# Earlier weight combinations, w_out split ahead of time, and each quad's first product moved forward

## The diff under test

Four things change together. (1) The combinations are started after four tiles of chunk 1 instead of six, their buffers lie elsewhere, the loads of the next attention groups come at other places of the queue, and the cast to the high part moves from GpSimd to ScalarE, one after each hidden tile 6 to 13 of chunk 1; the first quad's load no longer waits for the combinations' stores to have landed. (2) `w_out` is loaded and split during chunk 8 by GpSimd, stored, and loaded back in two parts after the last quad; `w_in` is loaded behind that. (3) On VectorE and ScalarE the "21" block goes ahead of "22" and "11", and the reciprocal and the input blocks of the next chunk are cut in two. (4) On TensorE a quad's first product stands directly behind the last product of the quad in front, followed by two down-projection parts together.

```diff
+NEXT_GROUPS = {2: 0, 4: 1}
+COMBOS_AT = {f: f - 6 for f in range(6, 14)}
...
-    STAGES, STAGE_TILES = 2, 6
+    STAGES, STAGE_TILES = 2, (4, 6)
...
+    def slot_of_quad(n):
+        return (n + 1) % WSLOTS
...
+    WO_LOAD = ALL_QUADS - QUADS + WSLOTS - 1
+    WO_STORES = {WO_LOAD + 2: GT // 2, WO_LOAD + 3: GT}
...
                 if use:
-                    sp.wait_ge(combos_made[i], use)
+                    sp.wait_ge(s_all, 2 * (q - STAGES) + 2)
...
             load_group(2, 2)
+            sp.wait_ge(plain_out, 6 * 16)
+            sp.wait_ge(ffn1_done, hidden_before(1) + STAGE_TILES[0])
+            load_stage(0)
             load_group(2, 3)
-            sp.wait_ge(plain_out, 6 * 16)
-            sp.wait_ge(ffn1_done, hidden_before(1) + STAGE_TILES)
-            load_stage(0)
+            sp.wait_ge(ffn1_done, hidden_before(1) + STAGE_TILES[1])
             load_stage(1)
-            load_group(3, 0)
             store_combos(0)
             load_stage(2)
-            load_group(3, 1)
             for q in range(1, QUADS):
+                if q in NEXT_GROUPS:
+                    load_group(3, NEXT_GROUPS[q])
                 store_combos(q)
                 if q + 2 < QUADS:
                     load_stage(q + 2)
+            sp.wait_ge(ffn1_done, hidden_before(1) + 2 * SEVEN)
+            load_quad(0)
             for i in range(STAGES):
                 sp.wait_ge(combos_out[i], 32 * (QUADS // STAGES))
-            sp.wait_ge(ffn1_done, hidden_before(1) + 2 * SEVEN)
-            load_quad(0)
+            sp.wait_ge(ffn1_done, hidden_before(2))
             load_quad(1)
-            sp.wait_ge(ffn1_done, hidden_before(2))
             load_quad(2)
...
                 load_quad(n)
+                if n == WO_LOAD:
+                    sp.wait_ge(block_lo, SEVEN * CHUNKS_BY_QUADS)
+                    sp.dma_start(stage_wo_raw[:, :, :], w_out.rearrange("(f p) n -> p f n", p=P)).then_inc(wo_raw_in, 16)
+                if n in WO_STORES:
+                    upto = WO_STORES[n]
+                    tiles = slice(upto - GT // 2, upto)
+                    sp.wait_ge(wo_split, upto)
+                    sp.dma_start(wo_dram[:, 0, tiles, :], stage_wo_hi[:, tiles, :].bitcast(F32)).then_inc(wo_out, 16)
+                    sp.dma_start(wo_dram[:, 1, tiles, :], stage_wo_lo[:, tiles, :].bitcast(F32)).then_inc(wo_out, 16)
+                    if upto == GT:
+                        sp.wait_ge(wo_out, 4 * 16)
+                        sp.dma_start(wi_raw[:, :, :], w_in.rearrange("(k p) n -> p k n", p=P)).then_inc(weights_in[-1], 16)
...
-            sp.dma_start(wo_raw[:, :, :], w_out.rearrange("(f p) n -> p f n", p=P)).then_inc(weights_in[-1], 16)
+            sp.dma_start(woh[:, :, :].bitcast(F32), wo_dram[:, 0, :, :]).then_inc(wo_in, 16)
+            sp.dma_start(wol[:, :, :].bitcast(F32), wo_dram[:, 1, :, :]).then_inc(wo_in, 16)
...
-                pool.wait_ge(s_all, 2 * q + 2)
-                nc.gpsimd.tensor_copy(s_hi[i][:, :, :], sums[:, :, :]).then_inc(s_cast, 1)
...
+            def cast_combos(q):
+                i, use = q % STAGES, q // STAGES
+                act.wait_ge(s_all, 2 * q + 2)
+                if use:
+                    act.wait_ge(combos_out[i], 32 * use)
+                nc.scalar.copy(s_hi[i][:, :, :], s_raw[i][:, :, :]).then_inc(s_cast, 1)
...
-            def quad(c, q, attend, score_next):
-                n = (c - FIRST_QUADS) * QUADS + q
-                pe.wait_ge(quad_in[n % WSLOTS], 16 * (n // WSLOTS + 1))
+            def first_product(n):
+                pe.wait_ge(quad_in[slot_of_quad(n)], 16 * (n // WSLOTS + 1))
                 if n == 0:
                     pe.wait_ge(hl_done, hidden_before(FIRST_QUADS))
                 else:
-                    pe.wait_ge(quad_lo, 4 * n - 1)
+                    pe.wait_ge(quad_lo, 4 * n - 3)
                 product(n, ps_run, A11, 0, True, p1_done)
-                downs(n, 0)
...
                 product(n, ps_five, S4, 6, False, p3_done)
+                if n + 1 < ALL_QUADS:
+                    first_product(n + 1)
                 downs(n, 3)
+                if n + 1 < ALL_QUADS:
+                    downs(n + 1, 0)
...
                     if q == QUADS - 1:
                         scale(c + 1)
-                        make_blocks(c + 1)
                         take_block(c + 1, 0)
...
-                quad_lo_of(n, 1, "22", sum_22)
-                quad_lo_of(n, 2, "11", sum_11)
-                quad_lo_of(n, 3, "21", ps_run)
+                quad_lo_of(n, 1, "21", ps_run)
+                quad_lo_of(n, 2, "22", sum_22)
+                quad_lo_of(n, 3, "11", sum_11)
...
                     if q == VAR_QUAD:
-                        scale_by_rstd(c + 1)
+                        invert(c + 1, 0)
+                    if q == QUADS - 1:
+                        make_blocks(c + 1, (0, 1))
                 dve.wait_ge(p3_done, n + 1)
                 nc.vector.tensor_tensor(sum_12, ps_five, snap_u, ALU.add).then_inc(last_added, 1)
                 if attend:
                     if pair is not None and pair + 1 == GP and score_next:
                         less_max(*after(c + 1, pair))
+                    if q == VAR_QUAD:
+                        invert(c + 1, 1)
                     if q == QUADS - 1:
+                        make_blocks(c + 1, (2, 3))
                         take_block(c + 1, 1)
```

More of the change, by code:

```diff
@@ L76, in build @@
     x2_dram = nc.dram_tensor("x2_scratch", (P, KC, T), F32, kind="Internal").ap()
+    wo_dram = nc.dram_tensor("wo_scratch", (P, 2, GT, D), F32, kind="Internal").ap()
     wq_dram = nc.dram_tensor("wq_scratch", (P, QUADS, 2, SEVEN, 2 * P), F32, kind="Internal").ap()
@@ L154, in build @@
     assert used[0] <= w1h_at + 2 * FT * W1_TILE
-    STAGES, STAGE_TILES = 2, 6
[L156 to L160, removed]
+    STAGES, STAGE_TILES = 2, (4, 6)
+    w1l_at = w1h_at + FT * W1_TILE
+    raw_at = (w1h_at, w1l_at + 2 * W1_TILE)
+    sums_at = (w1l_at, w1h_at + 4 * W1_TILE)
+    sums_hi_at = (w1h_at + 2 * W1_TILE, w1l_at + 4 * W1_TILE)
+    stage_raw = [at(f"stage_raw{i}", [2, KC * P], F32, raw_at[i]) for i in range(STAGES)]
+    s_raw = [at(f"s_raw{i}", [4, 2 * P], F32, sums_at[i]) for i in range(STAGES)]
+    s_lo = [at(f"s_lo{i}", [4, 2 * P], F32R, sums_at[i]) for i in range(STAGES)]
+    s_hi = [at(f"s_hi{i}", [4, 2 * P], F32R, sums_hi_at[i]) for i in range(STAGES)]
+    def slot_of_quad(n):
+        return (n + 1) % WSLOTS
     used[0] = w1h_at
@@ L164, in build @@
     assert used[0] <= w1h_at + (FT + 1) * W1_TILE
-    wo_raw = at("wo_raw", [GT, D], F32, used[0])
     wol = place("wol", [GT, D], F32R)
@@ L172, in build @@
     wih, wil, wi_raw = split_weight("wi", [KC, F2])
+    stage_wo_raw = at("stage_wo_raw", [GT, D], F32, rest_at)
+    stage_wo_lo = at("stage_wo_lo", [GT, D], F32R, rest_at)
+    stage_wo_hi = at("stage_wo_hi", [GT, D], F32R, rest_at + 4 * GT * D)
     y_raw = place("y_raw", [KC, S])
@@ L243, in build @@
     FIRST_QUADS = 2
-    BEFORE_QUADS = 3 * FT
     CHUNKS_BY_QUADS = NC - FIRST_QUADS
     ALL_QUADS = QUADS * CHUNKS_BY_QUADS
+    WO_LOAD = ALL_QUADS - QUADS + WSLOTS - 1
+    WO_STORES = {WO_LOAD + 2: GT // 2, WO_LOAD + 3: GT}
     TWO = (slice(0, 2), slice(2, 4))
@@ L301, in build @@
     first_in = [sem(f"first_in{i}") for i in range(GP - SLOTS)]
-    weights_in = [sem(f"weights_in{i}") for i in range(2 * F1 // D + 2)]
+    weights_in = [sem(f"weights_in{i}") for i in range(2 * F1 // D + 1)]
     gain_in, taps_in, ident_zero, ones_raw = sem("gain_in"), sem("taps_in"), sem("ident_zero"), sem("ones_raw")
@@ L319, in build @@
     s_one, s_two, s_all, s_cast = sem("s_one"), sem("s_two"), sem("s_all"), sem("s_cast")
+    wo_raw_in, wo_cast, wo_split, wo_out, wo_in = sem("wo_raw_in"), sem("wo_cast"), sem("wo_split"), sem("wo_out"), sem("wo_in")
     quad_in = [sem(f"quad_in{i}") for i in range(WSLOTS)]
@@ L338, in need @@
             eng.wait_ge(s, value)
-    W_IN, W_OUT, W_END = 2 * FT, 2 * FT + GT, 2 * FT + 2 * GT
+    W_IN, W_OUT = 2 * FT, 2 * FT + GT
     PER_LOAD = D // P
@@ L359, in piece @@
             return n, w2_raw[:, f, :], w2h[:, f, :], w2l[:, f, :]
[L360 to L366, removed]
+        k, half = divmod(p - W_IN, F2 // D)
+        cols = slice(half * D, (half + 1) * D)
+        return 2 * FT // PER_LOAD, wi_raw[:, k, cols], wih[:, k, cols], wil[:, k, cols]
     def split_hi(eng, copy, p):
@@ L376, in split_lo @@
         else:
-            pool.wait_ge(wh_act, turn_of(p) + 1 if p < W_IN else p + 1 - (W_OUT - W_IN))
+            pool.wait_ge(wh_act, turn_of(p) + 1)
         _, raw, hi, lo = piece(p)
@@ L460, in load_quad @@
                     sp.wait_ge(p3_done, n - WSLOTS + 1)
-                sp.dma_start(wq[n % WSLOTS][:, :, :, :].bitcast(F32), wq_dram[:, n % QUADS, :, :, :]).then_inc(quad_in[n % WSLOTS], 16)
+                sp.dma_start(wq[slot_of_quad(n)][:, :, :, :].bitcast(F32), wq_dram[:, n % QUADS, :, :, :]).then_inc(quad_in[slot_of_quad(n)], 16)
```

(65 more changed lines are left out.)

## The program it belongs to

```python
# attention inside chunks of 64, 8 heads of 64, 8 x 576 rows
attn = softmax(q_c @ k_c.T / 8);  x = attn @ v_c            # (8, 576, 512)
# first feed-forward network, d_model 512, hidden 2048
xn = (x - mean) / sqrt(var + 1e-6) * g_ln
x = x + relu(xn @ w_ch1) @ w_ch2
# second one, hidden 1024, a gate from a convolution of 3 taps
h = relu(x @ w_in)
gate = sigmoid(conv3(h, conv_w))
out = (h * gate) @ w_out
```

## Where the time went without the edit

| | before |
|---|---|
| median of 3 runs | 1305.49 us |
| the profiled execution's own time | 1307.29 us |
| its span in the profile | 1305.5 us |
| TensorE busy | 97% |
| VectorE, ScalarE, GpSimd busy | 61%, 35%, 10% |
| mean granted TensorE clock | 0.991 |
| chain that ended last | PE 85%, DVE 8%, POOL 3%, DMA 1% |

### One profiled run, no edit

How to read it: one execution, slowest core, us unless ns; L and a number is a source line. 1 busy time by engine, 2 the same in 40 slices (tenths; PEclk the granted TensorE clock), 3 DMA queues, 4 the chain that set the end, 5 groups by cost and what they waited for, 6 DMA issues and landing times.

```text
span 1305.5 us, 23809 instructions
## 1 busy us (share of the span) xinstructions
PE 1265.9 (97%) x9762; PEld 1136.8 (87%) x9762; DVE 793.7 (61%) x1357; ACT 460.6 (35%) x930; POOL 127.6 (10%) x121
## 2 busy tenths in 40 slices
PE   7999996799999999999999999999899999999999
PEld 7999885688888888888888888999799999989987
DVE  6666556457657567567666557226866756666661
ACT  4733221333334424334334333226533323323330
POOL 3900078000000000000000000042100000000000
PEclk9999998799999999999999999999999999999999
DMA  8216355665554654564554644543110101101001
GB/s 347 67 65 218 114 194 201 272 237 194 200 193 190 226 211 179 199 236 169 213 206 165 248 170 166 205 158 134 37 51 36 61 32 44 68 16 60 33 17 57
DMA packets 48076, 192.19 MB, mean 147 GB/s; under 512 B 3952, under 2 KB 10096, under 8 KB 40304
## 3 DMA queue, kind: packets, MB, share of 16 engines
q1 hardware_dynamic: 43232, 181.43, 37.3%
q10 hardware_dynamic: 4752, 9.44, 1.9%
HBM read 157.30 MB, written 33.55 MB: 146 GB/s over the span
## 4 chain that ended last, share of the span: by engine, by line
PE 85%; DVE 8%; POOL 3%; DMA 1%; issue 1%; ACT 1%; SPq 0%; DVEq 0%; POOLq 0%; ACTq 0%
PE ps L573 20%; PE ps L574 20%; PE ps L575 20%; PE ps L725 7%; PE ps L727 6%; PE ps L726 6%; PE ps L621 3%; DVE ln_sum L1295 1%; PE ps L611 1%; DVE xc L1302 1%; DVE conv L1498 1%; PE ps L587 1%; POOL s_lo L556 1%; DMA wq<-wq_scratch 1%; DVE y_second L1484 0%
## 5 line engine op out<-in xcount | busy, mean ns | idle before, releaser
L573 PE MATMUL ps<-hh,w2h 128*128 128x512 f32 (+1 forms) x528 | 196.5, 372 | 0.0
L574 PE MATMUL ps<-hl,w2h 128*128 128x512 f32 (+1 forms) x528 | 194.3, 368 | 0.0
L575 PE MATMUL ps<-hh,w2l 128*128 128x512 f32 (+1 forms) x528 | 192.6, 365 | 0.0
L725 PE MATMUL ps<-xnh,wq 128*128 128x256 f32 x448 | 127.3, 284 | 20.1 <-DMA wq<-wq_scratch 17.7
L726 PE MATMUL ps<-xnl,wq 128*128 128x256 f32 x448 | 127.0, 283 | 0.0
L727 PE MATMUL ps<-xnh,wq 128*128 128x256 f32 x448 | 126.9, 283 | 0.0
L1359 DVE TENSOR_TENSOR sum_sb<-ps,snap_sb 128x256 f32<-128x256 f32 x56 | 23.7, 424 | 162.4 <-PE ps L727 162.4
L573 PE MATMUL ps<-woh,gh 128*128 128x512 f32 x288 | 113.0, 392 | 2.3 <-DVE gl L1509 2.3
L575 PEld LDWEIGHTS ps<-hh,w2l 128*128 128x128 f32 x528 | 100.0, 189 | 17.1
L575 PE MATMUL ps<-woh,gl 128*128 128x512 f32 x288 | 113.0, 392 | 0.0
L574 PE MATMUL ps<-wol,gh 128*128 128x512 f32 x288 | 113.0, 392 | 0.0
(11 more groups left out here) (148 smaller groups left out, 3140.7 us busy)
## 6 DMA issues: line engine op xcount, KB each, us to landing
wq<-wq_scratch SPq DMA_DIRECT2D x56, 1792.0 KB, 6.7
qv_sb<-in_qv SPq DMA_DIRECT2D x34, 512.0 KB, 7.5
y_raw<-x_scratch SPq DMA_DIRECT2D x8, 1152.0 KB, 5.7
out<-o_sb SPq DMA_DIRECT2D x36, 256.0 KB, 2.0
k_sb<-in_kk SPq DMA_DIRECT2D x34, 256.0 KB, 7.7
w_raw<-in_w SPq DMA_DIRECT2D x8, 1024.0 KB, 11.8
x_scratch<-x_cur ACTq DMA_DIRECT2D x5, 1024.0 KB, 6.1
stage_raw<-in_w SPq DMA_DIRECT2D x16, 256.0 KB, 4.3
```

Source lines behind the costliest of these rows:

```text
L573: nc.tensor.matmul(o, wh, xh, start=first, stop=False)
L574: nc.tensor.matmul(o, wh, xl, start=False, stop=False)
L575: return nc.tensor.matmul(o, wl, xh, start=False, stop=last)
L725: nc.tensor.matmul(o, wh, xh, start=start and k == 0, stop=False, skip_group_check=True)
```

## On the chip

Change in run time: -1.5%.

| | before | after |
|---|---|---|
| median of 4 runs | 1305.72 us | 1287.28 us |
| ratio, 95% interval | | 0.9853 (0.9835 to 0.9871) |
| the profiled execution's own time | 1307.29 us | 1286.78 us |
| its span | 1305.5 us | 1285.0 us |
| TensorE, VectorE, ScalarE, GpSimd busy | 97, 61, 35, 10% | 98, 62, 36, 9% |

The kernel is 1.5% faster. The span can be cut at three marks: the first product of the first quad, the end of the last quad's products (where GpSimd's waiting memsets of `h_pad` start), and the end.

The account below looks back on a forecast made before the run. The prediction took TensorE to bound nearly the whole span, with gains only where it idles or runs at low clock. Terms 11 + 1 + 4 + 2 + 1 = 19 us gave 1286 us, range 1277 to 1297.

Parts of the forecast that it names:

- the start of the quads: Before the first quad: combinations end near 216, its load overlaps the last store and lands near 225; 11 us saved.
- The cast on ScalarE: Combinations in chunk 1: moving the cast doesn't shorten their cycle, since GpSimd waits for it before the low part.
- way to end slower: ScalarE late in relus or second block late at chunk edges; new waits of some 25 us, about 1312 us; slower 0.03.
- The third stage: Between 908 and 940: splitting of w_out moves into chunk 8, saving 4 of TensorE's 5.3 idle us.
- the chunk edges: Where S4 waits for VectorE's sums, 2.4 us lost: moving block making behind the sums saves perhaps 2 us.
- the two down-projection parts together: On TensorE in the quads: two downs together save perhaps 1 us.
- The low clock: Behind the first quad's wait: 3.6 us at half clock cost about 1.8 us, of which perhaps 1 us goes.

## Afterwards

### Why the prediction was right

It forecast 1286 us and 1287.3 was measured, by the causes below. Their microseconds are from one trace before and one after, 20.5 us apart; the medians are 18.4 us apart, since the execution traced before ran 1.6 us above its median and the one after 0.5 us below.

**The main cause, the start of the quads, 9.1 us.** The prediction said that the first quad's weights ended a serial chain of combinations on GpSimd, store and load, that the loads no longer held behind attention groups and the earlier start would close a gap in it, and that load and last store would overlap: combinations ending near 216, load landing near 225, 11 us. They ended at 218.1 and landed at 227.3. That the queue's order is the larger part is shown: the kernel before with a single attention load moved behind four combinations took 1299.6 us, 7.3 us less, and started the quads 7.1 us earlier. The 11 us were 2 too many: the wait fell by 13.2 us, but the change also put another attention load late, behind the store of the second combination. That made a new wait of 3.1 us in chunk 1, with 3.4 us at half clock behind it (about 1.7 us more), and TensorE arrived 4.2 us later. The prediction had seen loads freed from waiting behind attention groups, not the attention load now waiting behind them. With that load back at its place the combinations ended at 215.2 and the kernel took 1283.4 us. The place alone did not make the wait: with the load left there and only the cast back on GpSimd, the load went out 6.5 us earlier and the wait was gone.

**The cast on ScalarE.** The prediction gave it no gain, because GpSimd waits for it before the low part. That was right and too mild: with the cast back on GpSimd and all else as changed the kernel took 1274.6 us, 12.8 less. ScalarE's casts come one per tile of chunk 1, so GpSimd had its first sums at 149.6 and stood until 163.1. Without them the waits of 4.5 and 3.1 us went, and the 5.5 and 3.4 us at half clock behind them, which had cost about 4.5 us. The prediction's way to end slower, with ScalarE late in its relus or a block late at a chunk edge, did not come: TensorE shows no wait for either in the quads. The tie worked the other way, with GpSimd waiting for ScalarE.

**The third stage, 8.3 us.** The prediction counted 4 of TensorE's 5.3 idle microseconds between 908 and 940, for GpSimd's and ScalarE's splitting of `w_out`. The cause was right: with eight copies on ScalarE and eight subtractions on GpSimd put back in, this stage took 421.1 us, as before the change, instead of 412.8. Subtractions alone gave 4.5 us back, copies alone 1.2. The term was too small by half, because all of the 5.3 idle microseconds went, and so did two losses that the prediction didn't count. In the kernel before, TensorE ran at 0.50 of its clock from 938.1 to 941.4, behind the last of these waits, which cost about 1.7 us; after the change there is neither the wait nor that stretch. And for the same 324 matmuls in front of the first `w_out` product TensorE was busy 47.6 us before and 46.3 after; what made these 1.3 us was not traced.

The Trainium skill, page "SBUF — State Buffer", section "SBUF: two separate sides", says that VectorE and GpSimd share a port pair under an exclusive lock, and that whichever comes second, with two SBUF inputs on VectorE, blocks for the other's whole instruction. The traces agree: with both kinds of work put back, an operation of VectorE that began during a subtraction took 1.85 instead of 0.81 us and ended 0.6 us after it.

**The quads, 3.1 us.** The prediction had 2 us for the chunk edges and 1 for the two down-projection parts together. TensorE's waits for the sums there, 2.4 us in six chunks, are gone. But short waits in front of the value and score matmuls were 2.9 instead of 1.2 us, so all waits in the quads fell only from 4.1 to 3.4 us. The rest is matmuls that stand closer, and the two traces show 1.1 us of that: the period of a quad without attention, read from the same copy of ScalarE in successive quads of the last chunk, fell from 10.56 to 10.54 us, which is 1.1 us over 56. The parts weren't run one by one, so which of them did this isn't shown, and that 3 and 3.1 us agree is partly luck.

**The low clock, 0 us instead of 1.** The prediction read 3.6 us at half clock from a row that ends too early, and expected less of it after a shorter wait. After the wait of 17.7 us TensorE ran 5.3 us at 0.50 of the full clock, which cost about 2.7 us and not 1.8; after the wait of 4.5 us it ran 5.5 us at 0.50. The 3.4 us that came in chunk 1 and the 3.3 us that went in the third stage nearly cancel. Only without a wait, in the kernel with the cast back on GpSimd, did the first quad start at 1.00.

So the sum came out because errors cancelled, which is luck: 2 us too much at the start and 1 for the clock, 4 too little in the third stage.

### What to carry to other kernels

When an in-order queue loads for two consumers, write down which wait each load stands behind before and after a move: freeing one consumer's loads can hold the other's. Give a helper's step to another engine only if that engine's program order reaches it in time; here the idle engine at the right moment was the one that already had the work. When the clock falls around a wait, the wait costs more than its length: 3.1 us of standing cost about 1.7 us more here. Shortening the first quad's wait from 17.7 to 4.5 us gave none of this back, removing it did. Splitting work that stands beside a saturated VectorE is worth moving to a stage where VectorE has room, even at the price of a store and a load.

### What the runs showed of the hardware

The low clock cost about the same at the first quad after a short wait as after a long one: 5.5 us at 0.50 (1.2 of 2.4 GHz) after 4.5 us of standing, 5.3 us at 0.50 after 17.7. In such a stretch matmuls of 512 columns started 0.43 us apart, and 0.23 us at the full clock. The Trainium skill, page "TensorE: Matmul & The Clock Gate", section "Back-to-back issue gap", gives N/1.2 and N/2.4 + 2.5 ns for an isolated matmul of N columns at the low and the full clock, by estimate 0.427 and 0.216 us for 512 columns; the first agrees, the second is a little under the 0.23 us that these kernels show.

The costs of the two kinds of work that were added to batch 0 of the changed kernel, subtractions on GpSimd and copies on ScalarE, don't add: 4.5 and 1.2 us alone, 8.3 together. About 1.7 us of the difference is the clock: only together did they make a wait (2.3 us) with a half-clock stretch behind it, 3.4 us long. The subtractions in the joint kernel were also longer (1.36 to 2.42 us with two different inputs, about 1.04 to 1.66 with one read twice), so how much of the rest is overlap and how much is length stays open.
